# Moving VectorE's gate products within a fused attention and expert kernel, and one eviction ahead of a rounding

### Which function is being tuned?

```python
# 1 linear attention with a decaying state, 8 heads of 48
y[:, :, t] = r_t @ (state + (u * k_t) v_t^T);  state = w * state + k_t v_t^T
# 2 channel mixing
xn = (x - mean) / sqrt(var + 1e-6) * g_ln
x2 = x + max(xn @ w_ch1, 0) @ w_ch2          # 384 -> 1536 -> 384
# 3 mixture of 8 experts, one expert for each row
logits = x2 @ w_gate                          # 8 columns
local_gate = sigmoid(x2 @ w_local)            # 1 column
e = argmax(logits) if first row or local_gate < 0.5 else expert of the row before
out = softmax(logits)[e] * (max(x2 @ w1[e], 0) @ w2[e])
```

### What was edited?

VectorE's nine gate products of each tile get other places. In groups 2 to 4, the first four of a group's first tile are already done at the end of the group before, between the two residuals; in group 1 the first five stand ahead of the first hidden pair. Before the sixth pair (`hidden(g, range(5, NHP))`) there stood twelve gate products; now there are seven (eleven in group 1). The second tile's mask stands ahead of the fourth pair, and in groups with a state update the coefficient sums stand behind the masks. Apart from that, ScalarE's evictions of the second early slot's turned hidden rows (`early_turned(1)`) stand ahead of the rounding of the second piece of expert 1.

```diff
@@ ScalarE, after the last group
             early_hidden(1, 1)
             round_e(1, 0)
+            early_turned(1)
             round_e(1, 1)
-            early_turned(1)
@@ VectorE
             def group(g, ends=True):
                 t0, t1 = (g - 1) * 2, (g - 1) * 2 + 1
+                gates(t0, range(0 if g == 1 else 4, 5))
                 hidden(g, range(0, 1))
-                gates(t0, range(0, 2))
-                coefs(g * 2 + 2, 0)
+                if not ends:
+                    coefs(g * 2 + 2, 0)
                 masked(g * 2 + 2, bk[0:2], scT[0])
+                gates(t0, range(5, 7))
                 hidden(g, range(1, 2))
-                gates(t0, range(2, 4))
+                if ends:
+                    coefs(g * 2 + 2, 0)
+                gates(t0, range(7, 8))
                 hidden(g, range(2, 3))
                 if ends:
                     new_state(g * 2 + 2, 0, bk[3])
                 rows_of(g * 2 + 2, 0, bk[4])
-                gates(t0, range(4, 6))
-                coefs(g * 2 + 3, 1)
+                if not ends:
+                    coefs(g * 2 + 3, 1)
+                masked(g * 2 + 3, bk[0:2], scT[0])
+                if ends:
+                    coefs(g * 2 + 3, 1)
+                gates(t0, range(8, E + 1))
                 hidden(g, range(3, 4))
-                masked(g * 2 + 3, bk[0:2], scT[0])
-                gates(t0, range(6, E + 1))
+                gates(t1, range(0, 1))
                 hidden(g, range(4, 5))
                 if ends:
                     new_state(g * 2 + 3, 1, bk[3])
                 rows_of(g * 2 + 3, 1, bk[4])
                 means(g + 1)
-                gates(t1, range(0, 3))
+                gates(t1, range(1, 2))
                 hidden(g, range(5, NHP))
-                gates(t1, range(3, E + 1))
+                gates(t1, range(2, E + 1))
                 rows_done(g)
...
                 residual(g, 0)
                 turned(g + 1)
+                if 0 < g < NG - 2:
+                    gates(g * 2, range(0, 4))
                 residual(g, 1)
                 scales(g + 1)
```

### What did one profiled run look like?

The page is one execution under the profiler, slowest core; times in us unless marked ns, Lnnn a source line. Parts: engine busy times, 40 slices in busy tenths (PEclk is TensorE's granted clock), DMA queues, the critical chain, the costliest instruction groups (busy, mean ns, idle before and its releaser), DMA issues.

```text
span 391.3 us, 8879 instructions
## 1 busy us (share of the span) xinstructions
PE 373.7 (96%) x3071; PEld 339.4 (87%) x3071; DVE 275.9 (71%) x612; ACT 156.5 (40%) x283; POOL 135.2 (35%) x114
## 2 busy tenths in 40 slices
PE   8999999899989989999999998999999999999992
PEld 5889999899989989999999645799999999999981
DVE  7898778968895796787668659597656664647440
ACT  5556322212331321232342254288525852555520
POOL 2999774700840360000004005302332243223231
PEclk9999999999999999999999999999999999999997
DMA  7996623311500330500019394699893378111011
GB/s 213 334 337 187 199 97 109 111 38 59 154 22 22 108 107 20 183 3 20 22 39 324 106 320 145 200 372 320 274 339 126 106 224 325 42 34 47 20 46 41
DMA packets 32778, 56.67 MB, mean 145 GB/s; under 512 B 3277, under 2 KB 20339, under 8 KB 32608
## 3 DMA queue, kind: packets, MB, share of 16 engines
q1 hardware_dynamic: 30432, 49.84, 38.8%
q0 software_dynamic: 2304, 6.30, 5.3%
HBM read 51.41 MB, written 5.51 MB: 145 GB/s over the span
## 4 chain that ended last, share of the span: by engine, by line
PE 80%; DVE 11%; issue 3%; DMA 2%; ACT 1%; POOL 0%; SPq 0%; DVEq 0%; POOLq 0%; ACTq 0%
PE bank L1035 15%; PE bank L935 5%; PE bank L1362 5%; PE bank L937 5%; PE bank L936 5%; PE bank L1334 5%; PE bank L1370 5%; PE bank L1366 5%; PE bank L1338 5%; PE bank L1341 5%; DVE stage L1672 5%; PE bank L1351 3%; PE bank L950 3%; PE bank L1240 3%; PE bank L981 2%
## 5 line engine op out<-in xcount | busy, mean ns | idle before, releaser
L1035 PE MATMUL bank<-xnT_hi,parts 128*128 128x256 f32 x432 | 65.3, 287 | 0.2 <-ACT xnT_hi L724 0.2
L1035 PEld LDWEIGHTS bank<-xnT_hi,parts 128*128 128x128 f32 x432 | 56.6, 191 | 2.1 <-ACT xnT_hi L724 0.5
L731 ACT ACTIVATE parts<-bank 128x512 fp32r<-128x512 f32 x36 | 21.5, 597 | 89.6 <-PE bank L1035 89.5
L935 PE MATMUL bank<-parts 128*128 128x384 f32 x144 | 49.5, 344 | 4.4 <-DVE parts L1563 4.4
L665 POOL DMA_INDIRECT out_y<-late x14 | 21.2, 1515 | 93.2 <-DVE late L1945 93.2
L1672 DVE SCALAR_TENSOR_TENSOR stage<-stage 128x384 f32<-128x384 f32 x72 | 51.1, 758 | 0.0
L937 PE MATMUL bank<-parts 128*128 128x384 f32 x144 | 48.3, 335 | 0.0
L936 PE MATMUL bank<-parts 128*128 128x384 f32 x144 | 48.2, 335 | 0.0
L811 ACT ACTIVATE parts<-stage (+1 forms) x32 | 46.2, 1485 | 4.1 <-DMA stage<-in_w 3.9
L1914 DVE TENSOR_TENSOR parts<-stage,parts x24 | 41.1, 1755 | 5.7 <-ACT parts L811 5.2
L1035 PE MATMUL bank<-xnT_lo,parts 128*128 128x256 f32 x216 | 37.4, 282 | 0.0
(11 more groups left out here) (257 smaller groups left out, 730.5 us busy)
## 6 DMA issues: line engine op xcount, KB each, us to landing
stage<-in_w SPq DMA_DIRECT2D x36, 768.0 KB, 7.7
stage<-in_w_ch SPq DMA_DIRECT2D x6, 768.0 KB, 8.6
arena<-in_k_t SPq DMA_DIRECT2D x12, 224.0 KB, 3.4
arena<-in_r_t SPq DMA_DIRECT2D x12, 224.0 KB, 3.0
arena<-in_v_rows SPq DMA_DIRECT2D x12, 192.0 KB, 4.1
arena<-in_k_rows SPq DMA_DIRECT2D x12, 192.0 KB, 3.1
x_rows<-stage SPq DMA_DIRECT2D x12, 192.0 KB, 1.9
arena<-in_r_rows SPq DMA_DIRECT2D x10, 192.0 KB, 3.2
```

Source lines behind the costliest of these rows:

```text
L731: act.activation(hT_hi[:, 2 * q:2 * q + 2, :].rearrange("p a t -> p (a t)"), bk[6 + q % 2][:], ACT.Relu).then_inc(h_hi_ready, 1)
L935: pe.matmul(out_, a_lo, b_hi, start=start, stop=False)
L1035: mm = pe.matmul(acc, w[:, k, at], x[:, k, :], start=start and k == 0, stop=stop and k == KD - 1, skip_group_check=first and q == 0)
```

### How fast was the old version?

| | before |
|---|---|
| time, median of 3 runs | 391.5 us (391.08 to 393.39) |
| profiled execution, its own time | 393.07 us |
| its span in the profile | 391.3 us |
| TensorE matmul busy | 373.7 us (96%) |
| VectorE busy | 275.9 us (71%) |
| ScalarE busy | 156.5 us (40%) |
| GpSimd busy | 135.2 us (35%) |
| granted TensorE clock, mean | 0.994 of full |
| chain that ended last: TensorE, VectorE | 80%, 11% |

### What did the forecast say?

TensorE was taken to bound the kernel, busy 373.7 of 391.3 us at full granted clock, so only its gaps could be bought. The sum was 391.5 - 4.4 - 1.2 + 1.0 = 386.9 us, range 385.4 to 389.6.

### What happened to the run time?

Change in run time: -1.1%.

| | before | after |
|---|---|---|
| time, median of 4 runs | 392.06 us (391.08 to 393.39) | 387.81 us (387.45 to 388.33) |
| ratio to before, 95% interval | | 0.989 (0.9856 to 0.9925) |
| span of the profiled execution | 391.3 us | 385.9 us |
| TensorE matmul busy | 373.7 us | 373.9 us |
| VectorE busy | 275.9 us | 278.7 us |

The account below looks back on a forecast made before the run.

Parts of the forecast that it names:

- The sixth pair's wait: Second product, groups 1 to 3: VectorE's low part ready some 3 us earlier, before TensorE asks, minus 4.4 us.
- The new wait in group 1: Group 1's first low part, behind five gate products, ends near 57.6 us; TensorE needs it at 56.59: plus 1.0 us.
- The swap on ScalarE: Second early slot's output product starts near 241.7 us instead of 242.96, as evictions precede the rounding: minus 1.2 us, kept.
- The four gate products ahead of the second residual: Four products of about 0.5 us fit VectorE's 3.18 us idle before the second residual, even with one stretched.
- The way in which it would have ended slower: Later coefficient sums push GpSimd's products onto the four gates, 1.3 to 2.6 us each: 395 us; slower by over 1%: 0.05.

### Why was the prediction right?

The kernel became 4.25 us faster, 392.06 to 387.81 us, ratio 0.989. The cause is that in groups 2 and 3 TensorE no longer waits for VectorE's low part of the sixth hidden pair (-1.70 and -1.86 us from mark to mark), and that the second early slot's output no longer waits for a rounding on ScalarE (-1.33 us). The low part comes in time because gate products that VectorE did ahead of it now stand behind it or in its idle time: with three of them in each group put behind it, and nothing else changed, the kernel took 387.53 us (ratio 0.9862, 0.9818 to 0.9907). In group 1 the same gain of 1.66 us was given back by a new wait, which cost 1.79 us. The prediction had 386.9 us, 385.4 to 389.6, from a time before of 391.5 us: 4.6 us less, where 4.25 were measured. Its mechanisms were right, but two terms of its sum were too small by 0.8 us each, with opposite signs. That they cancelled is luck.

- **The sixth pair's wait, forecast -4.4 us.** The mechanism was right: with fewer gate products in front of it the low part was ready before TensorE asked in all three groups. It was to come some 3 us earlier; in group 2 it came 5.2 us earlier, counted from the group's start. The size of the term was too small. The waits listed 4.4 us, but with only the three gate products ahead of the sixth pair moved behind it, the groups became 1.67, 1.69 and 1.87 us shorter, 5.2 us in all. Each wait cost about 0.27 us more than the idle time listed: matmuls that last 335 ns follow each other every 173 ns, so the idle time starts to count only when the last has run out (0.16 us), and the next one starts 0.28 us behind the first after the wait instead of 0.17 (0.11 us).
- **The new wait in group 1, forecast +1.0 us.** Right in place, too small: 1.54 us idle, 1.79 us in the group's length. The sum took the first of the five gate products at an unstretched length. It took 1.34 us, because GpSimd was on a product of its own until 55.6 us. In the kernel with none done ahead five fit ahead of the first low part in the later groups, where VectorE had been idle (1.37 us in group 2 of before); in group 1 it had no idle time, since its small operations ahead of the low part were stretched beside GpSimd too (2.6 us against 0.9). With the first low part put back ahead of the gate products in group 1 the kernel took 385.58 us and this wait was gone. It was a fault of the change, not a cost that it had to pay.
- **The swap on ScalarE, forecast -1.2 us.** Measured 1.33 us in the kernel after and 1.32 us with the swap alone, from the same two marks. All of it was kept, as forecast: the expert slots behind it only follow TensorE. By time alone the swap can't be told from nothing (ratio 0.998, 0.9939 to 1.0021).
- **The four gate products ahead of the second residual, said to fit into 3.18 us of idle time.** They did, with 0.17 us to spare, but they were no part of the gain: with none done ahead the kernel took 387.15 us and its groups were as long as with them (33.01 us). What counts is how many gate products stand between the first low part and the sixth: twelve before, and six in the kernel after and in the one with none done ahead, in both of which the sixth low part of group 2 ends 3.7 us before TensorE takes it up. With nine, the three products moved and nothing else, it ends 1.9 us before.
- **The way in which it would have ended slower: GpSimd's products stretch the four and delay the next group.** The coefficient sums did not push GpSimd that far. With eight extra GpSimd products in each of groups 1 to 3 three or all of the four were stretched, to 0.9 to 1.17 us, and the kernel still took 387.59 us; it took twelve to lose 5.2 us, 392.83 us. The mechanism exists, and the slack in front of it was larger than the prediction granted.
- **What the prediction did not see: the clock.** It took TensorE's clock as full throughout. That was so in the profiled executions of both kernels, up to the last 4.3 and 1.6 us of the span, behind the last product. But in 57 executions with the three waits in them (before, and before with the swap alone) the mean granted clock was under 0.993 in 21, down to 0.984; in 42 executions without them (after and its variants, and before with the three products moved behind, all without more than one wait of 1.6 us on each of VectorE and ScalarE) it was never under 0.993. In ten executions with twelve extra GpSimd products, in whose profile TensorE waited 1.4, 0.9, 2.2 and 1.3 us, it was under 0.993 in three. With two more products ahead of the sixth pair, waits of up to 3.8 us, it was 0.979 to 0.986 in all six executions, and the kernel took 401.24 us against 394.39. So part of what the change brings is probably not in the sum of the idle times: it takes away occasions for a fall of the clock to 1.2 GHz around a wait. Two traces show such a fall, at all three waits of one and at the longest of the other; that the 21 executions lost their clock in the same way is argued from their means, for only one of them was profiled. How long a wait it takes is not settled: the profiled execution of before had waits of 1.4 to 1.6 us and no fall, one with 2.09 us had it, and one with 2.19 us did not.

The smallest form of the change is the best one measured, beside the one that mends group 1: the three gate products moved from ahead of the sixth pair to behind it, and the swap, took 385.8 us (ratio to before 0.9827, 0.9781 to 0.9873), with the last store issued 1.8 us earlier than in the kernel after, counted from the start of group 1.

### What carries over to other kernels?

When an engine that is not the bottleneck makes the bottleneck wait, look for the one instruction that is awaited and move filler work from ahead of it to behind it; check the first round of a loop by itself, where nothing has been done ahead. Price a wait of TensorE by the distance between two fixed marks and not by the idle time listed, which was 0.25 to 0.3 us too small for each of the four waits for VectorE here that went or came. Differences of 0.3% are read from such marks, not from times.

### What did the runs show of the hardware?

A VectorE operation with two inputs in SBUF and a GpSimd product slow each other: a gate product takes 0.55 us alone and mostly 1.17 to 1.67 us beside GpSimd, and between one and five of the 72 in an execution took 2.0 to 2.6 us there. In the run with eight extra GpSimd products these and the gate products beside them followed each other every 1.10 us, one for one, where the GpSimd products alone took 0.91 us each; the residuals and low parts, which read one input from PSUM, kept 0.61 and 0.69 us beside the same GpSimd work. It holds for the smallest operations too: of the 128x2 ones in group 1 of before, a product of two SBUF inputs took 0.84 us beside GpSimd and 0.16 us alone, and the one with a single input kept 0.17 us. The Trainium skill, "SBUF — State Buffer", section "Who interferes with whom", states that a VectorE instruction with two SBUF inputs contends with a GpSimd instruction that reads SBUF, and that one with at most one SBUF input, outside the two-port performance modes, does not. The trace agrees, by the durations just given.

Unexpected was TensorE's clock around short waits: 0.50 of full from about 79.0 to 82.4 us behind 2.09 us of idle time with the swap alone, and from about 78.6 to 85.5 us around the end of a wait of 3.83 us with two more gate products ahead of the sixth pair, after TensorE had been busy at the full clock for more than 20 us.
